# Doubled keys written by GpSimd, with the orders of all engines laid out anew

## What was changed

The doubling of k moves from a transfer issued by ScalarE to a GpSimd instruction in front of the scores of the same head. The orders within a step change on all five engines. Two changes of loads: the first q and k are loaded through two queues, the large parts by ScalarE's; and the stored early values are loaded ahead of the first weight parts of the gated layer, each waiting for its own store, not for all.

```diff
-        s_kdup = [sem(f"s_kdup{i}") for i in range(2)]
+        s_kdup = sem("s_kdup")
 # SyncE
             def load_early(n):
                 t0, w = TILES[ORDER1[n // U1]]
+                kept = U1 * ORDER1[n // U1] + n % U1
+                sp.wait_ge(s_vst[kept % 2], 16 * (kept // 2) + 16)
                 need(sp, s_g, n - 1)
...
-            load_qk(0)
+            for a, src in enumerate((q_d, k_d)):
+                sp.dma_start(raw[0:REST, 0, 4, a, :], src[0, 4 * P:S, :]).then_inc(s_raw[0], 16)
             load_qk(1)
-            load_v(0)
...
             load_decay(0)
             load_decay(1)
-            load_v(1)
+            load_v(0)
...
                 load_qk(s + 3)
-                for i in (1, 2, 3):
-                    early(s - 1, i)
-                for c in CUT_STEP.get(s + 3, []):
+                for c in CUT_STEP.get(s + 2, []):
                     load_part(c)
...
                 store_x(s - 2)
-                load_v(s + 2)
-                early(s - 1, 4)
-                early(s - 1, 5)
+                for i in range(1, 6):
+                    early(s - 1, i)
+                load_v(s + 1)
...
+            load_early(0)
+            load_early(1)
             loads_for(CUT_FIRST)
             loads_for(CUT_GO[0])
             x_stored(NH)
-            for i in range(2):
-                sp.wait_ge(s_vst[i], 16 * N_EARLY // 2)
-            load_early(0)
-            load_early(1)
 # GpSimd
+            def double_k(h):
+                if h not in HEADS:
+                    return
+                pool.wait_ge(s_khi, h + 1)
+                pool.wait_ge(s_mask, QT * h + 1)
+                nc.gpsimd.tensor_scalar(k2[0:D, h % 2, 0, :], k2[D:2 * D, h % 2, 0, :].bitcast(F32), 1.0, 1.0,
+                                        ALU.mult, ALU.mult).then_inc(s_kdup, 1)
+                pool.wait_ge(s_kdup, h + 1)
...
             for s in STEPS:
-                cut_v(s)
-                hide(s, 3)
+                hide(s - 1, 1)
+                hide(s - 1, 0)
+                cut_v(s - 1)
+                cut_v_lo(s - 2)
+                for c in CUT_STEP.get(s, []):
+                    part_hi(c)
+                hide(s, 4)
+                double_k(s)
                 if s in X_STEP:
                     add_x(*X_STEP[s])
+                hide(s, 3)
                 hide(s, 2)
                 scale(s - 1, 0)
                 scale(s - 1, 1)
                 scale(s - 1, 2)
                 scale(s - 1, 3)
-                hide(s, 1)
-                hide(s, 0)
-                cut_v_lo(s - 1)
                 scale(s - 1, 4)
-                hide(s + 1, 4)
-                for c in CUT_STEP.get(s + 2, []):
-                    part_hi(c)
 # ScalarE
+            for a, src in enumerate((q_d, k_d)):
+                act.dma_start(raw[:, 0, 0:4, a, :], src[0, 0:4 * P, :].rearrange("(c p) d -> p c d", p=P)
+                              ).then_inc(s_raw[0], 16)
...
-            def double_k(h):
-                if h not in HEADS:
-                    return
-                act.wait_ge(s_khi, h + 1)
-                act.dma_start(k2[0:D, h % 2, 0, :].bitcast(F32), k2[D:2 * D, h % 2, 0, :].bitcast(F32)
-                              ).then_inc(s_kdup[h % 2], 16)
...
                 exps(s, 4)
+                early(s - 1, 1)
+                early(s - 1, 2)
                 output(s - 2)
                 pt_hi(s - 1, 1)
                 pt_hi(s - 1, 2)
                 k_hi(s + 1)
+                early(s - 1, 3)
                 early(s - 1, 4)
                 early(s - 1, 5)
-                early(s, 0)
                 pt_hi(s - 1, 3)
-                double_k(s + 1)
+                exps(s, 3)
                 q_hi(s + 1)
-                exps(s, 3)
                 pt_hi(s - 1, 4)
...
-                early(s, 1)
-                early(s, 2)
                 if s + 1 in X_STEP:
                     cut_x(*X_STEP[s + 1])
-                early(s, 3)
+                early(s, 0)
 # VectorE
                 pt_lo(s - 1, 3)
-                q_lo(s + 1)
                 maxima(s, 1)
                 maxima(s, 0)
+                q_lo(s + 1)
                 pt_lo(s - 1, 4)
 # TensorE
-                    pe.wait_ge(s_kdup[h % 2], 16 * (h // 2) + 16)
+                    pe.wait_ge(s_kdup, h + 1)
...
                 scores(s, 3)
+                turn(s - 1, 1)
                 scores(s, 2)
-                turn(s - 1, 1)
```

## The program it belongs to

```python
def reference(q, k, v, f, moe_w_gate, moe_w_val, moe_w_out, moe2_w_in, moe2_w_out):
    cum = np.cumsum(np.log(np.clip(f, 0.0001, 1.0)), axis=-1)
    scores = q @ k.T / 8 + cum[:, :, :, None] - cum[:, :, None, :]
    scores = np.where(causal, -1e9, scores)
    attn = softmax(scores)
    x = (attn @ v) as (2304, 512)
    x = (sigmoid(x @ moe_w_gate) * (x @ moe_w_val)) @ moe_w_out
    h = x @ moe2_w_in
    return np.where(h > 0, h, np.exp(np.minimum(h, 0)) - 1) @ moe2_w_out
```

## The kernel as it stood

| what | value |
|---|---|
| median of three runs | 1120.13 us (1118.46 to 1121.33) |
| profiled execution | 1118.46 us, its span 1116.7 us |
| TensorE busy | 1060.5 us (95%) |
| VectorE, ScalarE, GpSimd busy | 522.0, 435.7, 278.7 us |
| share of TensorE in the chain that ended last | 89% |
| share of the doubling transfer (k<-k) in it | 4% |

### One profiled run, no edit

How to read it: one execution, slowest core, us unless ns; L and a number is a source line. 1 busy time by engine, 2 the same in 40 slices (tenths; PEclk the granted TensorE clock), 3 DMA queues, 4 the chain that set the end, 5 groups by cost and what they waited for, 6 DMA issues and landing times.

```text
span 1116.7 us, 14749 instructions
## 1 busy us (share of the span) xinstructions
PE 1060.5 (95%) x5392; PEld 904.1 (81%) x5392; DVE 522.0 (47%) x1080; ACT 435.7 (39%) x934; POOL 278.7 (25%) x489
## 2 busy tenths in 40 slices
PE   4777799999999899999999999999999999999998
PEld 3666688888887688888899888888888888888887
DVE  4676777676764353423232243443343343333343
ACT  3666677777876122222222111222222232222232
POOL 3576766766664220200000012100000000000000
PEclk9888899999999899999999999999999999999999
DMA  6566787876874541513211233220020020010010
GB/s 157 151 186 180 194 205 207 240 209 194 227 185 138 167 141 49 168 49 117 72 57 48 67 113 104 66 86 1 1 66 10 1 66 5 1 48 5 1 38 19
DMA packets 126935, 112.79 MB, mean 101 GB/s; under 512 B 64592, under 2 KB 87120, under 8 KB 126864
## 3 DMA queue, kind: packets, MB, share of 16 engines
q1 hardware_dynamic: 124304, 107.14, 33.9%
q10 hardware_dynamic: 2560, 4.72, 1.4%
HBM read 78.72 MB, written 28.39 MB: 96 GB/s over the span
## 4 chain that ended last, share of the span: by engine, by line
PE 89%; DMA 5%; DVE 2%; ACT 1%; issue 1%; SPq 1%; POOL 0%; DVEq 0%; POOLq 0%; ACTq 0%
PE ps L988 19%; PE ps L990 19%; PE ps L989 19%; PE ps L1099 17%; PE ps L983 6%; DMA k<-k 4%; PE ps L964 4%; PE ps L948 3%; PE ps L949 2%; PE ps L926 1%; DVE pt L752 1%; DVE probs L792 1%; ACT pt L644 1%; PE ps L978 0%; DMA decay<-cum_scratch 0%
## 5 line engine op out<-in xcount | busy, mean ns | idle before, releaser
L989 PE MATMUL ps<-acts,wgo 128*128 128x512 f32 (+1 forms) x460 | 169.3, 368 | 0.0
L990 PE MATMUL ps<-acts,wgo 128*128 128x512 f32 (+1 forms) x460 | 169.2, 368 | 0.0
L988 PE MATMUL ps<-acts,wgo 128*128 128x512 f32 (+1 forms) x460 | 169.2, 368 | 0.0
L752 DVE TENSOR_TENSOR hid<-gval,hid 128x512 fp32r<-128x512 f32 (+1 forms) x140 | 90.6, 647 | 90.0 <-ACT hid L739 51.4
L988 PE MATMUL ps<-acts,wv 128*128 128x512 f32 (+1 forms) x340 | 131.8, 388 | 0.0
L1099 PE MATMUL ps<-wgo,hid 128*128 128x512 f32 x540 | 130.8, 390 | 0.0
L990 PE MATMUL ps<-acts,wv 128*128 128x512 f32 (+1 forms) x340 | 125.7, 370 | 0.0
L989 PE MATMUL ps<-acts,wv 128*128 128x512 f32 (+1 forms) x340 | 125.5, 369 | 0.0
L737 ACT ACTIVATE sig<-ps 128x512 f32<-128x512 f32 (+1 forms) x80 | 44.5, 556 | 198.6 <-PE ps L990 198.6
L894 DVE TENSOR_SCALAR sig<-sig 128x512 f32<-128x512 f32 (+1 forms) x80 | 32.1, 401 | 186.3 <-ACT sig L737 186.3
L1099 PEld LDWEIGHTS ps<-wgo,hid 128*128 128x128 f32 x540 | 100.8, 188 | 20.4
(11 more groups left out here) (77 smaller groups left out, 1795.3 us busy)
## 6 DMA issues: line engine op xcount, KB each, us to landing
decay<-cum_scratch SPq DMA_DIRECT2D x64, 288.0 KB, 4.4
xp<-x_scratch SPq DMA_DIRECT2D x48, 256.0 KB, 3.9
x_scratch<-xo SPq DMA_DIRECT2D x64, 144.0 KB, 3.1
val_scratch<-gval SPq DMA_DIRECT2D x36, 256.0 KB, 3.8
vbuf<-val_scratch SPq DMA_DIRECT2D x36, 256.0 KB, 2.6
stage<-in_moe_w_out_dram SPq DMA_DIRECT2D x28, 256.0 KB, 3.6
k<-k ACTq DMA_DIRECT2D x32, 144.0 KB, 3.1
raw<-in_q_dram SPq DMA_DIRECT2D x32, 128.0 KB, 4.4
```

What stands on the lines that cost most here:

```text
L752: return nc.vector.tensor_tensor(dst, src, hi_part.bitcast(F32), ALU.subtract)
L988: nc.tensor.matmul(o, w(0), x(0), start=start, stop=False)
L989: nc.tensor.matmul(o, w(0), x(1), start=False, stop=False)
L990: return nc.tensor.matmul(o, w(1), x(0), start=False, stop=stop)
```

## A guess before measuring

Up to about 132 us TensorE was taken to wait in nearly all head steps, then to be filled by early MoE products until 345 us. Sum: 1120.1 - 6 + 2 + 0.8 = 1117 us, range 1109 to 1125.

## Timing with the edit

New time over old: 0.9957, so close to no change.

The changed kernel takes 1114.02 us (median of five runs, 1113.74 to 1116.38) against 1120.13 us; the ratio is 0.9957, its 95% interval 0.9944 to 0.9971: 0.43% faster. (The two medians by themselves give 0.9945, near the interval's end.) The profiled execution has a span of 1112.7 us, 4.0 us less than the 1116.7 us before.

The account below looks back on a forecast made before the run.

Parts of the forecast that it names:

- Waiting steps: Attention-head steps up to about 132 us, where TensorE waits: 0.5 us off each of 12 steps, 6 us in all.
- Filled steps: From 132 to 345 us early MoE products fill TensorE; what is taken off a wait there is worth little.
- The start: First copy waits for the first mask at 13.91 us; first maxima move from 14.4 to about 16.3: 2 us lost.
- The handover: Before the gated MoE: loading stored values first moves the weight parts about 0.8 us later, so the 4.33 us gap grows.
- The last heads: Last attention heads before the gated MoE: the prediction gave no term for them.
- The slower side: Filled steps: GpSimd's row, ending only about 0.5 us early, ends 0.3 us too late in 22 steps; about 1126 us.

## Afterwards

### Why the prediction was right in the time and only partly in its terms

The main cause of the measured outcome is the copy on GpSimd. The kernel before with the copy alone, all orders and loads unchanged, took 1109.9 us, 0.9% less than the kernel before; the changed kernel with the transfer put back took 1125.5 us, 0.6% more than it. The new orders and loads, taken together, cost 4 to 7 us, with the copy or without it. The whole change therefore gained only 0.43%.

**The time.** I forecast 1117 us in a range of 1109 to 1125, most likely faster by over 0.3%; it was 1114.0 us. That it came within 3 us is in part luck. The sum left out a gain of 5.7 us in the filled steps, and set against it were 2.6 us lost at the last heads, also left out, and 1.3 us more than forecast at the handover.

**Waiting steps, forecast 6 us.** The transfer was taken off and something else, at most 0.5 us earlier a step, was to end the wait. Measured 5.1 us over nine steps (2.8 us behind at head 0, 2.3 us ahead at head 9), 0.56 us a step. The size is less sure than it looks: two kernels with the same code in this stretch gained 2.0 and 5.9 us over it. What ends the waits now is mostly VectorE's work on q and on the turned probabilities, as argued: 4.6 and 15.5 us of TensorE's waits there, of which the turned probabilities had 13.2 us before already. In four steps the profile still puts 4.4 us down to the copy.

**Filled steps, forecast nothing: this step failed.** I took TensorE from 132 to 345 us as filled, because its matmuls are busy nearly all the time in the profile, and put little worth on the wait there. But the weight load queue shows 6.3 us of waits in nine of these steps, each until the transfer had landed. With the copy 20 steps took 199.6 us instead of 205.3 us: 5.7 us, the largest single term. With the transfer put back in the changed kernel they took 211.0 us. A matmul's end is modelled in the profile, so a short hole behind it is hidden in the matmul rows: they show 2.6 us in four waits. Even these four stood in the row of 20.8 us in 14 waits that I read for the waiting steps, where 18.2 us in ten belong. The median landing of 3.1 us also misled: in each of the nine steps TensorE could have taken the scores 3.3 us behind the issue, so only the slower transfers, up to 4.5 us, were late.

**The start, forecast 2 us lost.** The first copy waits for the first mask, and the first maxima went from 14.39 to 16.65 us: 2.3 us, and the output copy of head 0 came 2.8 us later. The mechanism was right. Whether it costs that at the end is open: with the first copy ahead of the mask the lead of 3.6 us at head 0 was gone by head 10, but kernels with the same code there differ by 3.3 us at head 10, and the median of 1112.6 us isn't separable from 1114.0 us.

**The handover, forecast 0.8 us lost.** The direction was right, for the reason given: two loads ahead delay the parts that VectorE takes before its first gate product. The gap grew from 4.33 to 6.38 us; with the parts first it is 4.19 us. The size was off, 2.1 us instead of 0.8: I counted only the issue of the two loads. The parts also took 4.4 us to be taken up by GpSimd instead of 3.5 us, behind 512 KB of other transfers, and the second of VectorE's parts came 0.5 us after the first was done.

**The last heads, forecast nothing.** In the new order of GpSimd an addition of x parts stands in one row with the rescales and the cut of v, 4.6 us without a break. VectorE's subtraction of two operands in SBUF, 0.69 us when alone, didn't end before that row did: 3.63 us, where it took 2.40 us in the old order. (In the 13 earlier steps with this subtraction it took 0.68 or 0.87 us beside such a row, so this doesn't happen always.) The Trainium skill ("GPSIMD Engine Reference", Key points) says that the two engines share their SBUF interfaces, with contention for VectorE instructions with two SBUF inputs; the trace agrees, with 2.40 and 3.63 us for the same instruction behind rows that ended 1.0 us apart. TensorE then waited 2.89 us and ran at 1.2 GHz until 348.9 us; with the addition held back the wait was 1.7 us, its clock stayed at 2.4 GHz, and head 31 ended 2.4 us earlier. The slip of the last two heads was 2.6 us: 1.2 us of it from the longer wait and 1.4 us from the clock, since the kernel with the weight parts loaded first, with the same wait (2.88 us) at full clock, slipped by 1.2 us only.

**The slower side.** I feared that GpSimd's row would end too late in the filled steps. Where the margin was least it ended 0.44 us before the scores' weights were loaded, near the 0.5 us of the forecast, and no filled step waited for it.

Left open: which of the reordered lines makes the orders slower with the transfer (211.0 us for the 20 filled steps against 205.3). The transfer's landing grew to at most 5.7 us, from 4.5, and 16 weight loads waited for it instead of nine, but no run takes the orders apart. With the copy, what the orders and loads cost is placed: the changed kernel's trace is 4.5 us longer than that of the copy alone, of which 2.6 us are at the last heads and 1.7 us at the handover.

### What to carry to other kernels

Read the weight load queue's waits, not only the matmuls', before calling a stretch of TensorE filled, and set the slack of a transfer against its slowest landing, not its median. When a change joins one replacement with a new order of all engines, time the replacement alone: here it was worth 9 us and the rest gave back half of it. Look at what stands first in an engine's order at a handover; a transfer put in front of the one that this instruction needs costs more than its issue. And before a term of 2 or 3 us is read off two traces in a stretch where the engine waits, compare traces of kernels that have the same code there: here they differed by up to 3.8 us over nine steps.

### What was not expected of the hardware

A GpSimd copy of 64 x 576 float32 from partitions 64 to 127 into 0 to 63 takes 0.67 us, the same for all 32, while the transfer for it took 2.4 to 4.5 us, and 5.7 us in another order of loads. At the last heads VectorE's subtraction of 128 x 512 with both operands in SBUF ended 0.54 to 0.55 us after GpSimd's unbroken row of instructions in all seven kernels: it took 3.6 us in four of them and 2.4 us in the three with a shorter row, where 0.69 us is its time alone. It was held to the end of the row. In 13 earlier steps it wasn't, and GpSimd's instruction took longer instead. The length of TensorE's wait alone doesn't tell what its clock does next. Waits of 2.89 to 2.90 us were followed by 3.2 us at the lower level in three kernels, and so was one of 2.2 us with the transfer put back; one of 2.88 us was not, nor were those of 1.66 to 1.70 us.
